# Pool waits for the first low halves of u inside its split of the second channel weights

## The edit

When Pool has split the first tile of w_ch2, it waits until DVE has made the four low halves of u of the first half batch, and then splits the other eleven.

```diff
             for f in range(HT):
                 if f % C2_GROUP == 0:
                     pool.wait_ge(c2_in[f // C2_GROUP], C2_GROUP * 16)
+                if f == 1:
+                    pool.wait_ge(u_lo, CT)
                 nc.gpsimd.tensor_scalar(c2[0][:, f, :], c2_raw[:, f, :], 1.0, 0.0, ALU.mult, ALU.add)\
                     .then_inc(c2_hi, 1)
                 pool.wait_ge(c2_hi, f + 1)
                 nc.gpsimd.tensor_tensor(c2[1][:, f, :], c2_raw[:, f, :], c2[0][:, f, :].bitcast(F32),
                                         ALU.subtract).then_inc(c2_lo, 1)
```

## What the kernel has to compute

```python
def _moe2_ref(x, w_tok1, w_tok2, w_ch1, w_ch2):
    xt = x.transpose(0, 2, 1)
    h = np.maximum(xt @ w_tok1, 0.0) @ w_tok2
    u = x + h.transpose(0, 2, 1)
    h2 = np.maximum(u @ w_ch1, 0.0) @ w_ch2      # (576x512 @ 512x1536, then 1536x512) per batch
    return (u + h2).astype(np.float32)
```

## Where the time went without the edit

| what | value |
|---|---|
| median of 3 runs | 948.93 us (946.55 to 955.01) |
| profiled execution, its own time | 945.7 us |
| its span | 943.8 us, granted TensorE clock 0.987 of full |
| TensorE matmul busy | 888.7 us, 94% |
| weight load busy | 826.9 us, 88% |
| DVE busy | 519.4 us, 55% |
| Pool busy | 397.4 us, 42% |
| ScalarE busy | 385.1 us, 41% |
| chain that ended last | PE 73%, issue 8%, DVE 7%, POOL 6%, ACT 4% |

### One profiled run, no edit

The page is one execution under the profiler, slowest core; times in us unless marked ns, Lnnn a source line. Parts: engine busy times, 40 slices in busy tenths (PEclk is TensorE's granted clock), DMA queues, the critical chain, the costliest instruction groups (busy, mean ns, idle before and its releaser), DMA issues.

```text
span 943.8 us, 18975 instructions
## 1 busy us (share of the span) xinstructions
PE 888.7 (94%) x6693; PEld 826.9 (88%) x6693; DVE 519.4 (55%) x1228; ACT 385.1 (41%) x985; POOL 397.4 (42%) x684
## 2 busy tenths in 40 slices
PE   5876799999999999999999989999999999999997
PEld 4665578889888898889899979999999999999996
DVE  3676768868788788787866743322323232323222
ACT  2665667465665656656634521211121112111110
POOL 4576986957769577786657336000000000000000
PEclk9997799999999999999999999999999999999999
DMA  4651212041320313212051240100010001000000
GB/s 107 195 167 39 63 40 64 20 96 41 87 64 20 95 39 85 59 30 70 2 184 29 74 159 1 51 26 1 25 50 25 0 25 50 25 0 26 1 26 26
DMA packets 79981, 51.62 MB, mean 55 GB/s; under 512 B 60320, under 2 KB 69088, under 8 KB 79904
## 3 DMA queue, kind: packets, MB, share of 16 engines
q1 hardware_dynamic: 79904, 50.63, 18.6%
HBM read 41.10 MB, written 9.51 MB: 54 GB/s over the span
## 4 chain that ended last, share of the span: by engine, by line
PE 73%; issue 8%; DVE 7%; POOL 6%; ACT 4%; DMA 1%; SPq 1%; DVEq 0%; POOLq 0%; ACTq 0%
PE psum L175 55%; PE psum L762 6%; PE psum L718 4%; PE psum L733 3%; POOL sq L643 2%; ACT z L946 2%; DVE z L1133 2%; POOL v_hl L566 1%; PE psum L699 1%; DVE p_t L1151 1%; PE psum L856 1%; POOL z L580 1%; POOL k_lo L647 1%; PE psum L743 1%; PE psum L836 1%
## 5 line engine op out<-in xcount | busy, mean ns | idle before, releaser
L175 PE MATMUL psum<-u_hi,c_hi 128*128 128x288 f32 x384 | 116.8, 304 | 2.9 <-DVE u_lo L1268 2.9
L1278 DVE SCALAR_TENSOR_TENSOR hid_lo<-psum,hid_hi 128x288 fp32r<-128x288 f32 x96 | 43.9, 457 | 132.9 <-ACT hid_hi L1052 132.9
L1052 ACT ACTIVATE hid_hi<-psum 128x288 fp32r<-128x288 f32 x96 | 39.5, 412 | 184.2 <-PE psum L175 184.2
L175 PE MATMUL psum<-hid_hi,c_hi 128*128 128x288 f32 x384 | 113.9, 297 | 0.0
L175 PE MATMUL psum<-u_hi,c_lo 128*128 128x288 f32 x384 | 113.8, 296 | 0.0
L175 PE MATMUL psum<-u_lo,c_hi 128*128 128x288 f32 x384 | 113.7, 296 | 0.0
L175 PE MATMUL psum<-hid_hi,c_lo 128*128 128x288 f32 x384 | 113.3, 295 | 0.0
L175 PE MATMUL psum<-hid_lo,c_hi 128*128 128x288 f32 x384 | 113.1, 295 | 0.0
L580 POOL TENSOR_SCALAR z<-cum_k,cum_qp 128x128 f32<-128x128 f32 (+4 forms) x160 | 92.3, 586 | 47.4 <-DMA cum_k<-cum_scratch 34.6
L946 ACT ACTIVATE z<-z,z_min 128x128 f32<-128x128 f32 (+4 forms) x160 | 95.1, 596 | 36.6 <-DVE z_min L1133 36.3
L1133 DVE CUSTOM_DVE_ANT_0 z<-psum,z 128x128 f32<-128x128 f32 (+4 forms) x160 | 70.5, 478 | 24.0 <-PE psum L718 17.6
(11 more groups left out here) (121 smaller groups left out, 2334.8 us busy)
## 6 DMA issues: line engine op xcount, KB each, us to landing
cum_k<-cum_scratch SPq DMA_DIRECT2D x32, 288.0 KB, 3.7
q_raw<-in_q SPq DMA_DIRECT2D x32, 144.0 KB, 2.6
k_raw<-in_k SPq DMA_DIRECT2D x32, 144.0 KB, 2.8
mixed_scratch<-gate SPq DMA_DIRECT2D x32, 144.0 KB, 1.8
x_t<-mixed_scratch SPq DMA_DIRECT2D x8, 576.0 KB, 4.4
out<-o_sb SPq DMA_DIRECT2D x24, 192.0 KB, 2.1
v_raw<-in_v SPq DMA_DIRECT2D x32, 128.0 KB, 2.4
c_raw<-in_moe_w_ch SPq DMA_DIRECT2D x4, 768.0 KB, 6.5
```

Of the source, the lines that this page charges most:

```text
L175: done = nc.tensor.matmul(out, w[a][0:r, tw, w_cols], x[b][0:r, tx, x_cols], start=first and n == 0 and m == 0, stop=last and n == len(til ...
L1052: nc.scalar.activation(hid[0][:, f % 3, :], s_bank[f % 2][:, 0:HALF], ACT.Relu).then_inc(hid_hi, 1)
L1278: nc.vector.scalar_tensor_tensor(hid[1][:, f % 3, :], s_bank[f % 2][:, 0:HALF], 0.0, hid[0][:, f % 3, :].bitcast(F32), ALU.max, ALU.subtra ...
```

## A guess before measuring

The prediction took TensorE to be bound by the four u_lo where the change acts. It added 1.45 us of waits and 0.8 us of clock to 2.2 us, and forecast 946.7 us, between 943.5 and 950.8 us.

## On the chip

About level: a run takes 0.45% less time than it did.

| what | before | after |
|---|---|---|
| median of 14 runs each | 948.64 us (946.05 to 955.80) | 945.12 us (941.46 to 948.01) |
| ratio after / before, 95% interval | | 0.9955 (0.9934 to 0.9975) |
| profiled execution, its own time | 945.7 us | 944.79 us |
| its span, granted clock | 943.8 us, 0.987 | 943.0 us, 0.984 |
| matmul, weight load busy | 888.7, 826.9 us | 890.9, 829.3 us |

The ratio is a gain of 4.3 us (948.64 x 0.0045), with an interval of 2.4 to 6.3 us; the two medians differ by 3.5 us. The two profiled spans differ by 0.8 us only, since this execution with the change was already 2.35 us late when it came to the changed place: the last h_lo, which stands before the four u_lo in both kernels, starts at 558.33 us before and at 560.68 us after.

What follows compares the result with a forecast made beforehand.

Steps and rivals of the forecast that it cites:

- TensorE is bound by the four u_lo here: First hidden group: TensorE lacks low halves of u; from the fourth, at 567.08 us, only its own matmuls remain.
- a slow u_lo is one that meets Pool's subtraction: Last two u_lo, 1.20 and 1.19 us, start during a c_lo subtraction and end about 0.32 us after it.
- it takes a Pool operation of two inputs: At the slow u_lo: DVE is held off while Pool is in an operation of two inputs.
- The term of 1.45 us for the waits: Third and fourth u_lo fall to 0.46 to 0.50 us; gains add, 0.7 + 0.7 = about 1.45 us.
- half a dip, 0.8 us: Behind the fourth u_lo: clock at 0.50 for some 3 us loses about 1.5 us; half counted, 0.8 us.
- Pool's lateness costs nothing: Pool resumes near 565.6 us, ends near 589 us at latest, 6 us later; TensorE does not catch up.
- another u_lo may meet Pool later: After the pause: another u_lo may meet Pool, but behind queued matmuls; no size given.
- The sum, 2.2 us: Whole gain at the changed place: 1.45 us from the waits plus 0.8 us from the clock.
- The forecast time, 946.7 us: Whole kernel: 946.7 us, between 943.5 and 950.8 us; within 1% 0.95, faster 0.02, slower 0.03.

## Review

### Why the prediction had the cause right and the gain too small

The main cause of the measured gain is that u_lo, a DVE (VectorE) subtraction with two inputs in SBUF, the on-chip memory where the tiles lie, no longer meets Pool's split of the second channel weights. In two profiled executions of the kernel before, the fourth u_lo ended 8.00 and 9.16 us after the last h_lo, with the change 6.49 us. TensorE waits for it, and behind it runs 255 matmuls without a wait. The second part is TensorE's clock: the 255 matmuls took 35.49 and 35.39 us before, and 33.95 us with the change. Together that is 3.05 and 4.10 us of the stretch from the end of the last h_lo to TensorE's next transposes. Of the 4.10 us, 0.45 us are not the change's to remove: they come from the subtraction of Pool's first tile, which still runs ahead of the pause and met the first u_lo in the second execution. The same meeting cost 0.14 to 0.31 us in three executions of kernels with a pause. So the change is worth an estimated 3.05 to 3.65 us here. The 14 timed runs of each kernel give 4.3 us (2.4 to 6.3), ratio 0.9955 (0.9934 to 0.9975). Behind the stretch all eight profiled executions took the same, 342.9 to 343.1 us, so the gain does not come from elsewhere.

Point by point:

- That TensorE is bound by the four u_lo here, and nothing else behind them until the next transposes, held. When two spare DVE subtractions ahead of the third and of the fourth made them late again while Pool stood still, the stretch grew by 1.61 us, all but 0.15 us of it by them; the cause of the lateness did not matter.
- It was said that a slow u_lo is one that meets Pool's subtraction, and that it ends some 0.32 us after that. This held. With Pool let go after three u_lo, only the fourth was slow: 1.43 us, ended 0.31 us after the subtraction; the others 0.46 us. The Trainium skill says in SBUF — State Buffer, section Who interferes with whom, that "A DVE instruction with two SBUF inputs contends with a GpSimd instruction that reads SBUF". The traces agree: the u_lo took 1.43 us beside the subtraction, while u_t and hid_lo, which take one input from PSUM (where TensorE's results land), kept their 0.44 to 0.46 us beside Pool. That DMA traffic made u_lo slow is ruled out: in the second execution of before the fourth u_lo took 1.19 us while the DMA share was 0.00, and with the change the third took 0.46 us at a share of 0.94.
- That it takes a Pool operation of two inputs was too narrow. With the change two later u_lo met roundings, of one input, and took 0.57 and 0.60 us. A rounding is cheap for its length, not by its kind: with six roundings let into the pause the second, third and fourth u_lo kept their 0.46 us, and the stretch grew by 0.13 us only, which is what the first u_lo lost to the subtraction ahead of the pause (0.60 us and not 0.46).
- The term of 1.45 us for the waits was right for the execution that it was read from, 1.51 us, and too small for the other. It counted two slow u_lo of four, from one profiled execution, in which the second u_lo happened to come 0.20 us before a subtraction ended. In the second execution the four took 0.91, 1.22, 1.20 and 1.19 us, together 2.67 us (9.16 less 6.49), of which the change can remove some 2.22 us. Pool starts when its weights have landed, 0.64 us ahead of the end of the last h_lo in the first execution (558.39 against 559.03) and 0.38 us behind it in the second (562.44 against 562.06), so what meets what moves from one execution to the next.
- The clock was counted as half a dip, 0.8 us, and this is the term that was mis-sized in both executions. It measured 1.54 and 1.44 us: the dip was there in both executions of before, and in none of the three profiled kernels in which Pool paused and DVE did nothing extra. With TensorE's waits filled by transposes and nothing else changed there was no dip, 33.96 us; with waits of 2.07 and 2.22 us and Pool standing still there was one, 35.50 us. Each is one execution; that the dips of the kernel before come from TensorE's waits is the likely reading and not proven. The Trainium skill says in TensorE: Matmul & The Clock Gate, section What's actually happening, that the gate goes by how busy the engine has been recently; these two runs agree.
- That Pool's lateness costs nothing held: it ended at 589.94 us (about 589 was forecast, and the whole execution ran 2.35 us late), with no TensorE wait for a c_lo. That another u_lo may meet Pool later, but behind queued matmuls, held too: the fifth took 1.01 us, and TensorE did not wait for it.
- The sum, 2.2 us, is about half of the measured 4.3 us and just outside its interval; the two medians differ by 3.5 us. The forecast time, 946.7 us, was 1.6 us above the measured 945.12 us.

What stays open is how often the clock falls. With waits of TensorE of 1.33 and 1.49 us it stayed up, with 1.38 and 1.48 us it fell; one profile of each doesn't say what decides between two cases so alike. How often the kernel before has two or four slow u_lo was not counted either: it is two executions, and a third with filled waits, which had 0.72, 1.22, 1.20 and 1.20 us. Whether a pause ahead of Pool's first tile would also save what the first u_lo can lose, up to 0.45 us here, was not run.

### What to carry to other kernels

Before bulk work goes to Pool, look for DVE operations with two SBUF inputs on the chain in the same microseconds; if Pool has time in hand, let it stand until they are through, or give it its short operations first. Look too at the bulk operation just ahead of the pause, as it can still meet the first of them. Judge such a local change from a mark just ahead of it to one just behind it in the same trace, as the spans here differed by 0.8 us where the place gained 3.05 us. And price a meeting of two engines that are not ordered to each other from more than one execution, or for all its members, and not only for those that met in the one at hand.

### What the runs showed of the hardware beyond that

The hold goes both ways and can lock two engines in step. Undisturbed, the u_lo follow each other every 1.41 us; in the second execution of before three of them started at 565.70, 567.87 and 570.01 us, 2.15 us apart, which is Pool's time for one tile when u_lo is in its way. Its timeline there:

```profile
565.32 1.29 POOL L673 TENSOR_TENSOR c_lo<-c_raw,c_hi 128x512 fp32r<-128x512 f32 x1
566.57 0.83 POOL L670 TENSOR_SCALAR c_hi<-c_raw 128x512 fp32r<-128x512 f32 x1
567.49 1.26 POOL L673 TENSOR_TENSOR c_lo<-c_raw,c_hi 128x512 fp32r<-128x512 f32 x1
```

The rounding behind each held u_lo takes 0.83 and not 0.62 us. So each u_lo is released when a subtraction ends and delays the rounding, and the next u_lo, behind its u_t and ScalarE's u_hi, comes when the next subtraction has begun. In the three profiled executions without a pause, every u_lo of these four that followed a caught one was caught too. This is why the price was 1.51 us in one execution and 2.67 us in the other: some 0.75 us for each u_lo caught near the start of a subtraction, and 0.45 us for the first of the second execution, caught in its middle. With six roundings alone in the pause the lock was at two roundings for one u_lo (0.58 + 0.83 = 1.41 us), and there it cost DVE nothing.
